# Forming the folded weights of a mixture of experts in fp32 on 64x32 tiles of TensorE, head by head

**Profile.** How to read it: one execution, slowest core, us unless ns; L and a number is a source line. 1 busy time by engine, 2 the same in 40 slices (tenths; PEclk the granted TensorE clock), 3 DMA queues, 4 the chain that set the end, 5 groups by cost and what they waited for, 6 DMA issues and landing times.

```text
span 1105.7 us, 14766 instructions
## 1 busy us (share of the span) xinstructions
PE 1095.5 (99%) x5775; PEld 940.9 (85%) x5775; DVE 715.8 (65%) x1339; ACT 430.9 (39%) x907; POOL 3.4 (0%) x9
## 2 busy tenths in 40 slices
PE   8999999999999999999999999999999999999998
PEld 5777888898888888988889889888988888898887
DVE  6888665465465456456456464588776867777676
ACT  3333434234143143243243233454534545444353
POOL 1000000000000000000000000000000000000000
PEclk9999999999999999999999999999999999999999
DMA  9430202002002001011010020001000000000111
GB/s 366 147 126 1 77 1 77 1 1 76 2 1 76 1 21 57 2 39 39 2 57 20 1 76 1 1 20 39 20 20 19 20 20 19 19 1 1 58 56 58
DMA packets 11907, 45.27 MB, mean 41 GB/s; under 512 B 1344, under 2 KB 1344, under 8 KB 10432
## 3 DMA queue, kind: packets, MB, share of 16 engines
q1 hardware_dynamic: 11840, 44.34, 11.5%
HBM read 39.62 MB, written 4.72 MB: 40 GB/s over the span
## 4 chain that ended last, share of the span: by engine, by line
PE 98%; DVE 1%; issue 0%; ACT 0%; POOL 0%; POOLq 0%; DVEq 0%
PE bank L619 12%; PE bank L620 12%; PE bank L621 12%; PE bank L605 6%; PE bank L607 6%; PE bank L606 6%; PE bank L728 6%; PE bank L726 6%; PE bank L735 6%; PE bank L727 6%; PE bank L737 6%; PE bank L736 6%; PE bank L539 1%; PE bank L540 1%; PE bank L541 1%; PE bank L495 1%
## 5 line engine op out<-in xcount | busy, mean ns | idle before, releaser
L924 ACT ACTIVATE part_hi<-bank 128x288 fp32r<-128x288 f32 (+1 forms) x280 | 95.3, 361 | 263.4 <-PE bank L607 263.4
L619 PE MATMUL bank<-down_hi,part_hi 128*128 128x512 f32 x504 | 197.0, 391 | 0.0
L621 PE MATMUL bank<-down_hi,part_lo 128*128 128x512 f32 x504 | 196.2, 389 | 0.0
L620 PE MATMUL bank<-down_lo,part_hi 128*128 128x512 f32 x504 | 196.2, 389 | 0.0
L1229 DVE SCALAR_TENSOR_TENSOR part_lo<-bank,part_hi 128x288 fp32r<-128x288 f32 (+1 forms) x280 | 106.1, 395 | 76.3 <-ACT part_hi L924 76.2
L605 PE MATMUL bank<-a_hi,wp_hi 128*128 128x288 f32 (+2 forms) x512 | 152.5, 298 | 0.6 <-DVE a_lo L1081 0.4
L607 PE MATMUL bank<-a_hi,wp_lo 128*128 128x288 f32 (+2 forms) x512 | 151.9, 297 | 0.0
L606 PE MATMUL bank<-a_lo,wp_hi 128*128 128x288 f32 (+2 forms) x512 | 151.7, 296 | 0.0
L1240 DVE SCALAR_TENSOR_TENSOR acc<-bank,pn,acc 128x512 f32<-128x512 f32 x126 | 87.5, 750 | 70.8 <-PE bank L621 70.7
L726 PE MATMUL bank<-x_turned,up_hi 128*128 (+2 forms) x320 | 117.8, 368 | 0.0
L728 PE MATMUL bank<-x_turned,up_lo 128*128 (+2 forms) x320 | 117.6, 368 | 0.0
(11 more groups left out here) (108 smaller groups left out, 1557.0 us busy)
## 6 DMA issues: line engine op xcount, KB each, us to landing
stage<-weights SPq DMA_DIRECT2D x44, 512.0 KB, 3.3
qT<-q_t SPq DMA_DIRECT2D x4, 1152.0 KB, 7.4
vS<-v_s SPq DMA_DIRECT2D x4, 1024.0 KB, 6.2
kT<-k_t SPq DMA_DIRECT2D x3, 1152.0 KB, 7.0
out<-acc SPq DMA_DIRECT2D x3, 1024.0 KB, 4.4
raw_rows<-weights SPq DMA_DIRECT2D x4, 512.0 KB, 12.1
out<-acc SPq DMA_DIRECT2D x6, 256.0 KB, 2.1
kT<-k_t SPq DMA_DIRECT2D x2, 576.0 KB, 4.7
```

Of the source, the lines that this page charges most:

```text
L619: nc.tensor.matmul(to, s_hi, w_hi, start=(f == 0), stop=False)
L620: nc.tensor.matmul(to, s_hi, w_lo, start=False, stop=False)
L621: mm = nc.tensor.matmul(to, s_lo, w_hi, start=False, stop=(f == SLICES - 1))
```

**Timings so far.**

| what | value |
|---|---|
| time, median of 3 | 1106.73 us |
| profiled execution, its time and span | 1107.52 us, 1105.7 us |
| TensorE busy | 1095.5 us (99% of the span) |
| chain that ended last | PE 98%, DVE 1% |
| VectorE busy, ScalarE busy | 715.8 us, 430.9 us |
| folded weights of groups 1 to 7 (L539, L540, L541) | 168 matmuls, 512 columns each |
| folded weights of group 0 (L547) | 32 recorded instructions, 7.6 us busy |
| first split of down weights inside the chain (L1138) | from 20.61 us, 0.60 us |
| granted clock of TensorE | 1.00 in all stretches read |

**Task.**

```python
p_packed = sm_attn(p, k, v)              # 4 batches, 8 heads, 32 packed keys per head, head_dim 64
out = sm_attn(q, p_packed, p_packed)     # 576 tokens per batch
x = out, heads side by side              # 2304 tokens x 512 features
for e in range(4):                       # 1024 hidden features per expert
    h = np.maximum(x @ w1[e], 0.0)
    y += prob[:, e:e + 1] * (h @ w2[e])
h = y @ w_in                             # 2048 hidden features
return (h - np.tanh(h)) @ w_out
```

**Patch.** The folded weights of every group are now formed in fp32 for one batch at a time. Each head's 64 features are one half of TensorE's rows, and its 32 packed keys are one quarter of its columns, so that a batch takes 8 matmuls of K 64, M 32 and 512 columns, each on its own 64x32 tile of the array. The packed values are laid out so that two successive matmuls use different halves of the rows and different PSUM banks. The up weights of the expert groups are no longer split; they are loaded as one transfer of a group. The down weights are loaded and split two rows at a time. `p` of batch 0 is loaded and placed alone, that of the other batches later.

```diff
-                nc.tensor.matmul(to, p_hi, up_hi[0][:, pair, :], start=True, stop=False)
-                nc.tensor.matmul(to, p_hi, up_lo[0][:, pair, :], start=False, stop=False)
-                nc.tensor.matmul(to, p_lo, up_hi[0][:, pair, :], start=False, stop=True).then_inc(w_formed, 1)
...
-            def first_product(b):
-                for pair in range(PAIRS):
...
-                    mm = nc.tensor.matmul(bank[rows_of(b, pair), WP_BANK[min(b, 1)][pair // 2], :],
-                                          pp_t[b % 2][:, pair, :], raw_rows[:, pair, 0, :], start=True, stop=True)
+            def weight_product(par, b, banks):
+
+                for quarter in range(4):
+                    for g in range(KEY_TILES):
+                        pair = 2 * g + (quarter // 2 ^ b % 2)
+                        rows = head_rows(pair, quarter)
+                        keys = slice(quarter % 2 * PACK, quarter % 2 * PACK + PACK)
+                        mm = nc.tensor.matmul(bank[quarter * PACK:(quarter + 1) * PACK, banks[g], :],
+                                              pp_t[rows, b, pair, keys], raw_up[par][rows, pair, :],
+                                              start=True, stop=True)
+                mm.then_inc(w_formed, 1)
+def head_rows(pair, quarter):
+    half = (quarter + pair // 2) % 2
+    return slice(64 * half, 64 * half + 64)
...
             if batch == 0:
-                return group, 1
+                return [(group, 2), (group, 3)]
             if batch == 2 and not (isinstance(group, int) and group + 1 == MOE_GROUPS):
-                return group + 1, 0
+                return [(group + 1, 0), (group + 1, 1)]
...
                     for at_bank, column in batch_blocks(b):
                         down(par, f, at_bank, part_hi[f][:, column:column + P], part_lo[f][:, column:column + P])
+                        if formed and at_bank == 0:
+                            weight_product(par if b == 0 else 1 - par, formed[1], WP_LATER_BANKS)
...
-            sp.dma_start(p_raw[:], p_t).then_inc(p_loaded, 16)
+            sp.dma_start(p_raw[:, 0:PAIRS], p_t[:, 0:PAIRS]).then_inc(p_loaded, 16)
             load_k(0)
             load_v(0)
             sp.dma_start(prob_raw[:], probs).then_inc(prob_loaded, 16)
+            sp.wait_ge(p_loaded, 16)
+            sp.dma_start(p_raw[:, PAIRS:], p_t[:, PAIRS:]).then_inc(p_loaded, 16)
             load_q(0)
-            for row in range(2):
-                sp.dma_start(raw_rows[:, row], weights[0, row]).then_inc(raw_loaded[row], 16)
+            load_up(0)
...
             form_pp(0)
             copy_ppt(0)
-            down_low_first(0)
             shift2(0, 0)
             shift2(0, 1)
-            down_low_first(1)
             normalise2(0, 0)
...
+            for i in range(STAGES):
+                down_low(0, i)
```

More of the change, by code:

```diff
@@ L76 @@
 H_BANKS = 3
-PRODUCT_SLICE = (0, 1, 1, 2)
+PRODUCT_SLICES = (0, 2)
 SMALL_H = 2.0 ** -6
@@ L113, in rows_of, with product_index @@
     return slice(64 * half, 64 * half + 64)
[L116 to L122, removed]
+def head_rows(pair, quarter):
+    half = (quarter + pair // 2) % 2
+    return slice(64 * half, 64 * half + 64)
+def product_index(group, batch):
+    return group * BATCH + batch
 def build_program(nc, q_t, k_t, v_s, v_r, p_t, probs, weights, out):
@@ L184, in build_program @@
         a2T = [sb(f"a2T{i}", "x", i * 2 * UT * 4, [P, 2, UT]) for i in range(2)]
[L185 to L190, removed]
+        own_head = sb("own_head", "x", 2 * 2 * UT * 4, [P, 3 * HEAD_DIM])
+        assert 2 * 2 * UT * 4 + 3 * HEAD_DIM * 4 <= scratch
+        pp_t = sb("pp_t", "w1", 0, [P, BATCH, PAIRS, PAIR_KEYS])
+        pp_bytes = BATCH * PAIRS * PAIR_KEYS * 4
+        p_raw = sb("p_raw", "w1", pp_bytes, [P, BATCH * PAIRS, PACK])
         qk = PAIRS * SEQ * 4
         kT = [sb("kT0", "acc", 0, [P, PAIRS, SEQ]), sb("kT1", "x", zone[3], [P, PAIRS, SEQ])]
-        o = 2 * ppt_bytes
+        o = pp_bytes + BATCH * PAIRS * PACK * 4
         qT = [sb("qT0", "acc", qk, [P, PAIRS, SEQ]), sb("qT1", "w1", o, [P, PAIRS, SEQ])]
@@ L209, in build_program @@
         ppb = PAIRS * PAIR_KEYS * 4
[L210 to L214, removed]
+        pp = [sb(f"pp{i}", "hidden", o + i * ppb, [P, 2, P]) for i in range(2)]
+        assert o + 2 * ppb <= (2 * SLICES + 5) * hb
+        raw_up = [sb(f"raw_up{i}", "w0", i * wb, [P, KD, GROUP_F]) for i in range(2)]
         IDLE_BANK = 5
@@ L286, in build_program @@
         row_loaded = [sem(f"row_loaded{i}") for i in range(STAGES)]
-        raw_loaded = [sem(f"raw_loaded{i}") for i in range(SLICES)]
+        up_loaded = sem("up_loaded")
         row_hi = sem("row_hi")
@@ L351, in h_bank @@
             return H_BANK + n % H_BANKS
-        def up_half(group):
-            return group % 2 if group >= MOE_GROUPS else 0
         def weight_products(group, batch):
             if batch == 0:
-                return group, 1
+                return [(group, 2), (group, 3)]
             if batch == 2 and not (isinstance(group, int) and group + 1 == MOE_GROUPS):
-                return group + 1, 0
-            return None
-        def product_bank(pair):
-            return WP_LATER_BANK if pair % 2 == 0 else h_bank(BATCH_UPS - H_BANKS)
+                return [(group + 1, 0), (group + 1, 1)]
+            return []
+        WP_LATER_BANKS = (WP_LATER_BANK, h_bank(BATCH_UPS - H_BANKS))
         def early_turns(group, batch):
@@ L404, in load_q, with load_up, load_down @@
                 sp.dma_start(qT[min(b, 1)][:], q_t[b]).then_inc(q_loaded, 16)
+            def load_up(group):
+                if group >= 1:
+                    sp.wait_ge(up_loaded, 16 * group)
+                if group >= 2:
+                    sp.wait_ge(w_formed, product_index(group - 2, BATCH))
+                sp.dma_start(raw_up[group % 2][:],
+                             weights[group, :, :, 0, :].rearrange("r p d -> p r d")).then_inc(up_loaded, 16)
+            def load_down(group, i):
+                if group >= 1:
+                    sp.wait_ge(row_split, (group - 1) * SLICES + 2 * (i + 1))
+                sp.dma_start(stage[i][:],
+                             weights[group, 2 * i:2 * i + 2, :, 1, :].rearrange("r p d -> p r d")
+                             ).then_inc(row_loaded[i], 16)
             def load_row(group, row, slot):
                 sp.dma_start(stage[slot][:], weights[group, row]).then_inc(row_loaded[slot], 16)
-            sp.dma_start(p_raw[:], p_t).then_inc(p_loaded, 16)
+            sp.dma_start(p_raw[:, 0:PAIRS], p_t[:, 0:PAIRS]).then_inc(p_loaded, 16)
             load_k(0)
@@ L412, in _ @@
             sp.dma_start(prob_raw[:], probs).then_inc(prob_loaded, 16)
+            sp.wait_ge(p_loaded, 16)
+            sp.dma_start(p_raw[:, PAIRS:], p_t[:, PAIRS:]).then_inc(p_loaded, 16)
             load_q(0)
-            for row in range(2):
-                sp.dma_start(raw_rows[:, row], weights[0, row]).then_inc(raw_loaded[row], 16)
+            load_up(0)
             load_k(1)
-            for row in range(2, SLICES):
-                sp.dma_start(raw_rows[:, row], weights[0, row]).then_inc(raw_loaded[row], 16)
             load_v(1)
+            for i in range(STAGES):
+                load_down(0, i)
             load_q(1)
-            sp.wait_ge(p_ready, 2)
-            for slot in range(STAGES):
-                load_row(1, slot, slot)
             for b in range(2, BATCH):
@@ L427, in _ @@
                 load_q(b)
[L428 to L431, removed]
+                if b == 2:
+                    load_up(1)
+                    for i in range(STAGES):
+                        load_down(1, i)
+            for group in range(2, MOE_GROUPS):
+                load_up(group)
+                for i in range(STAGES):
+                    load_down(group, i)
+            for group in range(MOE_GROUPS, GROUPS):
                 for row in range(SLICES):
@@ L449, in _ @@
                                     pattern=[[-1, P]], channel_multiplier=1).then_inc(ident_ready, 1)
-            for part in (p_diag, ppt_hi, ppt_lo):
-                nc.gpsimd.memset(part[:].bitcast(F32), 0.0).then_inc(zeroed, 1)
+            nc.gpsimd.memset(p_diag[:], 0.0).then_inc(zeroed, 1)
         @block.tensor
@@ L594, in _ @@
             keep_busy(6)
-            first_product(0)
+            pe.wait_ge(up_loaded, 16)
+            weight_product(0, 0, WP_BANK[0])
             scores1(1, 1)
@@ L639, in _ @@
                     pe.wait_ge(a2_split, 2 * tile + 2)
-                    pe.wait_ge(wp_split, KEY_TILES * (pieces(tile)[-1][0] + 1))
+                    pe.wait_ge(wp_split, KEY_TILES * (product_index(0, pieces(tile)[-1][0]) + 1))
                 if step >= 2:
@@ L647, in _ @@
                 attention(3 * step + 2)
[L648 to L652, removed]
+                if step in PACKED_STEPS:
+                    b = PACKED_STEPS.index(step)
+                    if b == 0:
```

(139 more changed lines are left out.)

69 lines of the change are left out of this document (17 added, 52 removed).

**After the run.** Run time stayed within half a per cent, down by 0.4%.

The changed kernel takes 1102.55 us (median of 6, 1102.07 to 1103.14), the kernel before 1106.91 us in the same comparison: a ratio of 0.996, 95% interval 0.9948 to 0.9972. The profiled execution took 1102.41 us, its span is 1100.6 us against 1105.7 us. The medians are 4.4 us apart and the two traces 5.1 us, since the traced execution of the kernel before, 1107.52 us, lies 0.6 us above its median.

What follows compares the result with a forecast made beforehand. TensorE, 99% busy, was taken to bound the kernel; about -3 us (groups 1 to 7), -1.5 us (group 0) and 0 to -1 us (start) were summed to about -4.5 us: 1102.5 us, 8 chances in 10 between 1098 and 1122 us.

Steps and rivals of the forecast that it cites:

- The cost of a burst: Eight fp32 matmuls of one batch: about 1.25 us with staggered starts, 0.1 us less than before.
- Eight tiles at once: In each burst on TensorE, if all eight tiles run together, 512 columns take 0.85 us.
- The rival: Array starts only four tiles at once: burst 2.1 us, 0.7 us more, time near 1124 us; no separate chance given.
- Groups 1 to 7: 28 bursts replace split matmuls worth 38 us, each about 0.1 us cheaper: about -3 us.
- Group 0: L547 in group 0 shrinks by some 0.5 us per batch: -1.5 us.
- The start: Smaller p lands k earlier, 0.60 us down-weight split leaves the chain, part comes back through longer splits: 0 to -1 us.
- VectorE and ScalarE: Both engines lose work, which frees nothing, as TensorE hardly waits for them.

**Why the prediction was right.**

Predicted were 1102.5 us, measured 1102.55 us. The main cause of the outcome is that an fp32 product on eight 64x32 tiles costs 1.26 us per batch in the experts' groups, all tiles side by side, where the three split matmuls of each pair cost 1.36 us per batch. With the same products on two tiles and all else of the change kept, the kernel took 1129.44 us, 2% more than before. The change removes 38 us of TensorE's work there and puts 35 us in its place.

- **The cost of a burst** (the eight fp32 matmuls of one batch), forecast as 0.85 us of streaming and 0.37 us for entering, draining and leaving, 1.25 us in all with the staggered starts: right. Tiles with the products of two batches went from 19.98 to 19.77 us, which makes a burst 1.26 us. With half the columns, and so half of these weights left out, a burst was 0.43 us shorter, so the streaming is 0.85 us and the fixed part 0.41 us. That fixed part, 11.5 us in 28 bursts, is where most of the possible gain stays. It fits the Trainium skill, "TensorEngine Tiling (Array Packing)", Key Properties, which says that a change of the tiling mode drains TensorE; the page gives no size, and this case's is 0.41 us for both changes of mode and the drain of the burst together.
- **Eight tiles at once**, on which the sum stood: right. In the trace eight matmuls start within some 0.05 us and eight are in flight to the end; with only four of them, the others left out, the way over the burst was 1.31 us and not 1.34 us. The Trainium skill, "TensorE: Matmul & The Clock Gate", Measured speedup vs the span model, has a pack take the time of one matmul and about 4 ns for each further tile. An estimate by that figure is 0.02 us saved with four tiles less; this case measured 0.03 us. The section doesn't name fp32; here the model holds for it as far as this difference shows.
- **The rival**, that the array would start four tiles at once and the time end near 1124 us: it did not happen. It was read from a second tile that joined late in the packed products of the kernel before. These issue eight instructions in a row for the same tile, where the new burst issues two; that this made the tile late is a guess, since no run varied it, and the first scores, with four in a row, took 2.45 us in one trace and 3.11 us in another with the same start. Had it come true, a burst would have streamed as long as on two tiles, and with all bursts on two tiles the kernel took 1129.44 us.
- **Groups 1 to 7**, forecast -3 us: measured -3.2 us in the span, of which some 0.3 us are one tile without a burst that took 20.32 us in the trace of the kernel before, 20.02 us in that of the changed one, and 19.97 us as a rule. The 28 bursts at 0.1 us each give the other 2.9 us.
- **Group 0**, forecast -1.5 us: undersized. The term was 0.5 us per batch; from the start of the scores ahead of the burst to the up product behind it the traces give 0.70, 0.72 and 0.71 us for batches 1 to 3, 2.1 us. With group 0 put back on two tiles the kernel took 3.0 us more, 0.87 us of them for one burst of group 1 that was put back with it. The forecast gives no working for its 0.5 us. The traces show one: a burst streams 0.85 us less than on two tiles, and the step from the scores, which run on two tiles, to the burst costs 0.10 us more.
- **The start**, forecast 0 to -1 us: about 0.0 us in the traces, at the edge, and one of the two mechanisms named for its gain was wrong. The first up product came 1.30 us sooner, some 0.6 us of it because the first splits of down weights left VectorE's chain. The rest was to come from the smaller transfer of p, which should let k land earlier, and with p loaded and placed whole the kernel took 1102.42 us, no more. k did land earlier, at 6.45 to 6.65 us in all seven traces of the new start and at 7.29 us before, but with p whole too (6.60 us), so the size of p is not the cause; which part of the new start is, stays open. The gain is not kept in every execution either: in one of these traces the first scores took 3.11 us, about as long as before (3.17 us), and the first up product came only 0.64 us sooner. The forecast had part of the gain coming back; all of it did: 0.76 us because VectorE turns to the scores of batch 0 and the packed values of batch 1 only after two longer splits, 0.45 us in a wait for the low part of the second attention's weights, and 0.07 us around the scores of batch 1.

The chain that ended last in the changed kernel shows these splits (start us, us, what):

```profile
28.18 1.05 ACT down_hi L853
...
29.33 0.90 DVE down_lo L1114
...
30.47 1.22 DVE down_lo L1114
31.69 0.50 DVE a L1036
```

- **VectorE and ScalarE** lost 60 and 54 us of busy time and gave nothing, as forecast: in the experts' groups TensorE waits for neither, before or after, and tiles without a burst kept their 19.97 us.
- **The last layers**, not in the forecast, took 0.26 us more in the trace of the changed kernel with unchanged work. It lies within the spread of one kernel, 1102.07 to 1103.14 us, and was not followed up.
- **The last digit** is luck. The forecast's terms add to -4.5 us only with the start at nothing, and 1102.5 us is 4.2 us below the 1106.73 us it started from. In the traces group 0 gave 0.6 us more than its term, and the span fell by 5.1 us, where the medians fell by 4.4 us.

**What to carry to other kernels.**

Where a product has K 64 and M 32, plain fp32 on eight tiles can cost less than three split passes on the full array, and it saves the splitting; count one tile's passes over its columns plus a fixed price for each burst (here 0.85 + 0.41 us), not the sum of the matmuls. The fixed price is paid per burst, so make few and full ones, and put them next to other work on small tiles: behind the scores of group 0 the up product came 1.82 us after their start with a burst between and 0.80 us without (40.60 to 41.40 us in the trace of the changed kernel), so that a burst cost 1.02 us there and 1.26 us between products on the full array. Work taken from engines that TensorE doesn't wait for moved no time here, and a split moved from one place of the start to another may only change who waits.

**What was not expected.**

TensorE's clock at the start is fragile in the kernels with the new start. In the trace of the one with two tiles, TensorE waited 2.95 us for k of batch 1, and some 1.4 us after it had begun to work again the clock was granted at half, 1.2 and not 2.4 GHz, for some 3.4 us. Windows of that trace (stretch; us, PE, PEld, DVE, ACT and POOL busy; granted clock; DMA share; GB/s):

```profile
21.00:22.00 1.00, 1.00 (x10) 0.47 (x7) 0.97 (x3) 0.00 (x0) 0.00 (x0) 0.96 1.04 213
22.00:23.00 1.00, 1.00 (x7) 0.67 (x5) 0.96 (x3) 0.19 (x1) 0.00 (x0) 0.50 1.02 360
...
25.00:26.00 1.00, 1.00 (x6) 0.23 (x4) 0.00 (x0) 0.00 (x0) 0.00 (x0) 0.83 1.02 423
```

After waits of 2.42 us (changed kernel) and 1.86 us (p whole) it stayed at 1.00 in their traces; after 3.38 us (four of the eight matmuls) it fell, and in the trace with group 0 on two tiles it fell within a wait of 2.46 us, so the length of the wait alone doesn't decide. With k later and the clock at half, the first up product started at 30.27 us, and at 30.38 us in the trace with four of the eight matmuls, where the changed kernel had 28.25 us. Of 38 timed executions with the new start 18 had a mean granted clock of 0.997 to 0.999, of 33 of the kernel before 5. In the changed kernel those took 1102.92 and 1103.14 us, the others 1102.07 to 1102.68 us; with p whole, 1104.49 and 1105.08 us against 1102.27 to 1102.42 us. Asking for k first removed most of the wait (0.55 us left in its trace) and not the falls, so which idle stretch lets the clock fall there is open.

Within a burst, matmuls of both row halves write the same PSUM bank at the same time, each in its own quarter of the partitions, and none is held up: the eight start within some 0.05 us, and the burst costs 0.43 us per 256 columns, the time of one tile. (By the kernel's code the row halves come in the order 0, 1, 1, 0 and so on, so not every two successive matmuls use different halves; the bank changes with every matmul.) The Trainium skill, "TensorEngine Tiling (Array Packing)", Restrictions and Gotchas, says that different row tiles cannot access the same PSUM bank simultaneously; for tiles that lie in different column quarters too, this case measures otherwise, and the measurement decides.
